# Experts of a mixture: the two products with the high weights as one 512-column product into a split PSUM bank

**Profile.** One profiled execution on the slowest core, in us unless ns is written; L12 is line 12 of the kernel. 1 busy time (PEld: TensorE's weight loads), 2 busy tenths in 40 slices (PEclk: granted clock), 3 DMA queues, 4 the chain that ended last, 5 costly groups with the idle time before them and its releaser, 6 DMA issues.

```text
span 767.2 us, 14413 instructions
## 1 busy us (share of the span) xinstructions
PE 740.7 (97%) x4809; PEld 664.8 (87%) x4810; DVE 603.7 (79%) x1015; ACT 463.9 (60%) x896; POOL 380.7 (50%) x347
## 2 busy tenths in 40 slices
PE   7899999999999987999999999989999999999996
PEld 4799999999999965999999999968888888888884
DVE  5788888888888978866656556899998887787775
ACT  5778888778887872222122221367787776777673
POOL 3767767776656307754332454953452332224222
PEclk9999999999999997999999999999999999999998
DMA  9411112111140049575755557410000000001001
GB/s 249 129 32 33 42 31 50 32 31 33 40 142 12 1 153 305 160 241 204 250 194 182 177 196 250 162 58 1 0 1 1 26 29 1 0 1 42 14 1 55
DMA packets 70149, 68.28 MB, mean 89 GB/s; under 512 B 31704, under 2 KB 55128, under 8 KB 70112
## 3 DMA queue, kind: packets, MB, share of 16 engines
q1 hardware_dynamic: 67104, 60.31, 25.5%
q0 software_dynamic: 2080, 7.29, 2.5%
q10 hardware_dynamic: 928, 0.23, 0.1%
HBM read 56.99 MB, written 10.83 MB: 88 GB/s over the span
## 4 chain that ended last, share of the span: by engine, by line
PE 85%; DVE 6%; ACT 2%; POOL 2%; DMA 2%; issue 2%; POOLq 0%; SPq 0%; DVEq 0%; ACTq 0%
PE PS L594 18%; PE PS L596 17%; PE PS L595 17%; PE PS L461 8%; PE PS L435 4%; PE PS L436 4%; PE PS L420 4%; PE PS L421 4%; PE PS L402 3%; PE PS L444 2%; DVE w_low L1188 2%; POOL xs_dram L1034 2%; PE PS L394 1%; PE PS L590 1%; ACT PR L746 1%
## 5 line engine op out<-in xcount | busy, mean ns | idle before, releaser
L963 POOL TENSOR_SCALAR w_high<-w_raw 128x1024 fp32r<-128x1024 f32 x80 | 104.5, 1328 | 89.4 <-DMA w_raw<-in_moe_w 76.9
L1061 POOL TENSOR_TENSOR HL<-U,HH 128x512 fp32r<-128x512 f32 x47 | 61.7, 1313 | 165.4 <-ACT HH L887 165.4
L1204 DVE TENSOR_TENSOR PTL<-PS,PTH 128x384 fp32r<-128x384 f32 x192 | 98.0, 552 | 32.0 <-ACT PTH L772 31.6
L772 ACT ACTIVATE PTH<-PS 128x384 fp32r<-128x384 f32 x192 | 83.7, 490 | 42.7 <-PE PS L461 42.0
L1188 DVE TENSOR_TENSOR w_low<-w_raw,w_high 128x1024 fp32r<-128x1024 f32 x75 | 106.7, 1452 | 1.2 <-issue 1.0
L1117 DVE TENSOR_REDUCE NM<-PS 128x1 f32<-128x768 f32 x96 | 90.9, 948 | 0.0
L746 ACT ACTIVATE PR<-PS,NM 128x768 f32<-128x768 f32 x96 | 87.2, 909 | 1.5 <-DVE NM L1117 1.5
L461 PE MATMUL PS<-consts,PR 128*128 128x128 f32 x576 | 80.6, 276 | 3.4 <-ACT PR L746 3.4
L594 PE MATMUL PS<-LX,w_high 128*128 128x512 f32 x192 | 74.8, 390 | 2.0 <-DVE U L1438 2.0
L594 PE MATMUL PS<-w_high,HH 128*128 128x512 f32 x192 | 74.9, 390 | 1.9 <-POOL HL L1061 1.3
L594 PE MATMUL PS<-XH,w_high 128*128 128x256 f32 x256 | 73.6, 287 | 1.6 <-DVE XL L1359 1.5
(11 more groups left out here) (223 smaller groups left out, 1941.7 us busy)
## 6 DMA issues: line engine op xcount, KB each, us to landing
w_raw<-in_moe_w SPq DMA_DIRECT2D x64, 512.0 KB, 6.7
xs<-xs_dram SPq DMA_DIRECT2D x8, 578.0 KB, 3.9
w_raw<-in_moe_w_in SPq DMA_DIRECT2D x8, 512.0 KB, 6.2
w_raw<-in_moe_w_out SPq DMA_DIRECT2D x8, 512.0 KB, 5.6
QK<-in_q SPq DMA_DIRECT2D x16, 192.0 KB, 3.2
V<-in_v SPq DMA_DIRECT2D x16, 192.0 KB, 2.4
QK<-in_k SPq DMA_DIRECT2D x15, 192.0 KB, 3.4
x_dram<-XO SPq DMA_DIRECT2D x1, 1728.0 KB, 7.3
```

The costliest lines, as they stand in the source:

```text
L772: nc.scalar.activation(PTH[grp][:, 3 * hf:3 * hf + 3, at:at + P], pt_bank[hf].rearrange("p (a q) -> p a q", a=3), ACT.Copy).then_inc(pth_d ...
L963: return nc.gpsimd.tensor_scalar(HIGH[par][:, p, :], RAW[par][:, p, :], 1.0, 0.0, ALU.mult, ALU.add)
L1061: nc.gpsimd.tensor_tensor(GL[:, s % 4, :], U[s % 2][:, :], GH[:, s % 4, :].bitcast(F32), ALU.subtract).then_inc(gl_done, 1)
L1204: nc.vector.tensor_tensor(PTL[i // GT][:, 3 * hf:3 * hf + 3, at:at + P], pt_bank[hf].rearrange("p (a q) -> p a q", a=3), PTH[i // GT][:, 3 ...
```

**Timings so far.**

- time, median of 3 runs: 769.49 us (769.21 to 770.04)
- profiled execution: its own time / its span: 769.21 us / 767.2 us
- PE busy over the span: 740.7 us (97%)
- DVE busy / ACT busy / POOL busy: 603.7 (79%) / 463.9 (60%) / 380.7 (50%)
- stage of the experts on PE (first product of XH to first product of LX): 299.3 to 494.5 us
- shares of PE L594, L595, L596 in the chain that ended last: 18%, 17%, 17%

**Task.**

```python
expert_idx = np.argmax(logits, axis=1)
for e in range(E):                                   # E = 8
    mask = expert_idx == e
    h = np.maximum(x[mask] @ w1[e], 0.0)             # 512 -> 1024
    out[mask] = gate_w[mask, None] * (h @ w2[e])     # 1024 -> 512
```

**Change tried.** The row operands' high and low parts become one tensor with a leading axis of 2 (XC, HC). For a unit, one product of the high weights takes both parts, 2 x 256 columns, and fills a bank: its left half receives high x high, its right half high x low. The product with the low weights stays 256 wide and adds to the left half. The halves are then added: ScalarE copies the right half to SBUF, VectorE adds it to the left half in PSUM; after that the high and low parts are made as before. The hidden units are handed over in five groups, 2, 2, 2, 1, 1. The result units are joined likewise. A unit takes a bank of its own, so banks are reused in another order: units 4 and 5 stand in the banks of the transposes, which move ahead of the fourth result unit; the result banks are 6, 7, 2, 3.

```diff
+            def joint_products(bank, wh, wl, both, first, last):
+
+                nc.tensor.matmul(PS[:, bank, :], wh, both, start=first, stop=False)
+                return nc.tensor.matmul(PS[:, bank, 0:CH], wl, both[:, 0, :], start=False, stop=last)
+
+            def unit(n, par, cs=range(KD)):
+
+                for c in cs:
+                    m = slice(c * CH + (n % 2) * P, c * CH + (n % 2 + 1) * P)
+                    last = joint_products(n % 6, HIGH[par][:, n // 2, m], LOW[par][:, n // 2, m], XC[:, :, c, :], c == 0, c == KD - 1)
                 return last
...
+                        pe.wait_ge(y_right, i + 1)
+                        unit(2, par)
+                        unit(3, par).then_inc(h_ps, 1)
+                        pe.wait_ge(w_low, 8 * e + 3)
+                        unit(4, par)
+                        unit(5, par).then_inc(h_ps, 1)
+                        pe.wait_ge(w_low, 8 * e + 4)
+
+                        pe.wait_ge(hl_done, PARTS5 * i + 1)
+                        unit(6, par).then_inc(h_ps, 1)
+                        unit(7, par).then_inc(h_ps, 1)
                         for dp in range(2):
-
-                            pe.wait_ge((y_dve, y_act)[dp], i + 1)
+                            if dp == 0:
+                                pe.wait_ge(y_left, i + 1)
                             for d in range(2):
-                                if dp == 1 and d == 0:
+                                if dp == 1 and d == 1:
                                     transposes(i + 1)
                                 for f in range(8):
-                                    if dp == 0 and d == 0 and f % 2 == 0:
-                                        pe.wait_ge(hl_done, 4 * i + f // 2 + 1)
-                                        pe.wait_ge(w_low, 8 * e + 5 + f // 2)
+                                    if dp == 0 and d == 0:
+                                        if f % 2 == 0 or f == 7:
+                                            pe.wait_ge(hl_done, PARTS5 * i + (f // 2 if f < 7 else 4) + 1)
+                                        if f % 2 == 0:
+                                            pe.wait_ge(w_low, 8 * e + 5 + f // 2)
                                     m = slice((f % 2) * DM + (2 * dp + d) * P, (f % 2) * DM + (2 * dp + d + 1) * P)
-                                    last = cut_products(PS[:, 6 + dp, d * CH:(d + 1) * CH], HIGH[par][:, 4 + f // 2, m],
-                                                        LOW[par][:, 4 + f // 2, m], HH[:, f, :], HL[:, f, :], f == 0, f == 7)
+                                    last = joint_products((6, 2)[dp] + d, HIGH[par][:, 4 + f // 2, m], LOW[par][:, 4 + f // 2, m],
+                                                          HC[:, :, f, :], f == 0, f == 7)
                             last.then_inc(y_ps, 1)
...
+                        def left_over(half):
+                            act.wait_ge(y_ps, 2 * i + 1 + half)
+                            b = (6, 2)[half]
+                            nc.scalar.activation(YT[:, 2 * half:2 * half + 2, bass.ds(column(off, lo, i), CH)],
+                                                 PS[:, b:b + 2, CH:2 * CH], ACT.Copy).then_inc(y_lo, 1)
+
+                        for n, units in map(group_of, range(PARTS5)):
+                            act.wait_ge(h_ps, PARTS5 * i + n + 1)
+                            nc.scalar.activation(lo_part(units), unit_banks(units, lo=True), ACT.Copy).then_inc(lo_copied, 1)
+                            act.wait_ge(h_sum, PARTS5 * i + n + 1)
+                            nc.scalar.activation(HH[:, units, :], unit_banks(units), ACT.Relu).then_inc(hh_done, 1)
 
                         scale_chunk(i + 1)
+                        act.wait_ge(rows_sent, 16 * NT)
+                        left_over(0)
                         act.wait_ge(xl_done, 2 * i + 2)
                         cut_chunk(i + 1)
...
+                        left_over(1)
...
+                def sums(n, units):
+                    dve.wait_ge(lo_copied, PARTS5 * i + n + 1)
+                    nc.vector.tensor_tensor(unit_banks(units), unit_banks(units), lo_part(units), ALU.add).then_inc(h_sum, 1)
+
+                def lows(n, units):
+                    dve.wait_ge(hh_done, PARTS5 * i + n + 1)
+                    nc.vector.scalar_tensor_tensor(HL[:, units, :], unit_banks(units), 0.0, HH[:, units, :].bitcast(F32),
                                                    ALU.max, ALU.subtract).then_inc(hl_done, 1)
...
+                for n in range(3):
+                    sums(*group_of(n))
+                    if e is not None:
+                        low_piece(e, par, 5 + n)
+                    lows(*group_of(n))
+                sums(*group_of(3))
+                lows(*group_of(3))
+                sums(*group_of(4))
+                lows(*group_of(4))
                 if e is not None:
                     for p in range(3):
                         low_piece(e + 1, 1 - par, p)
+                dve.wait_ge(rows_sent, 16 * NT)
+                results(0, y_left)
+                if e is not None:
+                    low_piece(e + 1, 1 - par, 3)
                 cut_chunk(i + 1)
                 if e is not None:
-                    for p in range(3, 5):
-                        low_piece(e + 1, 1 - par, p)
-                dve.wait_ge(rows_sent, 16 * NT)
-                dve.wait_ge(y_ps, 2 * i + 1)
-                nc.vector.tensor_copy(YT[:, 0:2, bass.ds(column(off, lo, i), CH)],
-                                      PS[:, 6, :].rearrange("p (a t) -> p a t", a=2)).then_inc(y_dve, 1)
+                    low_piece(e + 1, 1 - par, 4)
+                results(1, y_right)
```

More of the change, by code:

```diff
@@ L40 @@
 LAG = 3
+PARTS5 = 5
 ONE = 1.0 + 1e-6
@@ L164, in program @@
         RAW, LOW, HIGH = zip(slot0, slot1)
-        HH, HL = sb("HH", [P, 8, CH], F32R), sb("HL", [P, 8, CH], F32R)
-        with nc.sbuf_tensor("XH", [P, KD, CH], F32R) as XH, nc.sbuf_tensor("XL", [P, KD, CH], F32R) as XL:
+        HC = sb("HC", [P, 2, 8, CH], F32R)
+        HH, HL = HC[:, 0, :, :], HC[:, 1, :, :]
+        with nc.sbuf_tensor("XC", [P, 2, KD, CH], F32R) as XC:
             pass
+        XH, XL = XC[:, 0, :, :], XC[:, 1, :, :]
         LX = [sb(f"LX{i}", [P, KD, LC], F32R) for i in range(2)]
@@ L197, in program @@
         tx_done, xh_done, xl_done, h_ps = (sem(n) for n in ("tx_done", "xh_done", "xl_done", "h_ps"))
-        hh_done, hl_done, y_ps, y_act, y_dve = (sem(n) for n in ("hh_done", "hl_done", "y_ps", "y_act", "y_dve"))
+        lo_copied, y_lo, h_sum, hh_done, hl_done, y_ps, act_idle = (sem(n) for n in ("lo_copied", "y_lo", "h_sum", "hh_done", "hl_done", "y_ps", "act_idle"))
+        y_left, y_right = sem("y_left"), sem("y_right")
         yh_done, first_high, first_low, yl_done, g3_done, g4_done = (sem(n) for n in ("yh_done", "first_high", "first_low", "yl_done", "g3_done", "g4_done"))
@@ L235, in program, with group_of, unit_banks, lo_part @@
         GH, GL = (x[:, :, :].rearrange("p (g a) t -> p g (a t)", a=2) for x in (HH, HL))
+        def group_of(n):
+            return n, slice(2 * n, 2 * n + 2) if n < 3 else slice(n + 3, n + 4)
+        def unit_banks(units, lo=False):
+            b = units.start % 6
+            return PS[:, b:b + units.stop - units.start, CH:2 * CH] if lo else PS[:, b:b + units.stop - units.start, 0:CH]
+        def lo_part(units):
+            w = units.stop - units.start
+            return U[1][:, 0:w * CH].rearrange("p (a t) -> p a t", a=w)
         def own(x, c, k):
@@ L349, in used_up @@
                 end, = bounds(sp, e, (1,))
-                sp.wait_ge(h_ps, 4 * end)
+                sp.wait_ge(h_ps, PARTS5 * end)
                 return end
@@ L612, in _ @@
             pe.wait_ge(table_done, 1)
+            pe.wait_ge(act_idle, 1)
             with pe.Fori(0, E // 2) as ep:
@@ L621, in _ @@
                         pe.wait_ge(xl_done, 2 * i + 1)
[L622 to L627, removed]
+                        pe.wait_ge(w_low, 8 * e + 1)
+                        unit(0, par, range(2))
@@ new lines, in _ @@
+                        pe.wait_ge(xl_done, 2 * i + 2)
+                        unit(0, par, range(2, KD))
+                        unit(1, par).then_inc(h_ps, 1)
+                        pe.wait_ge(w_low, 8 * e + 2)
+                        pe.wait_ge(y_right, i + 1)
[4 more added lines that the diff above has]
+                        unit(5, par).then_inc(h_ps, 1)
@@ L645, in first_product @@
                 s = STEPS * c + j
+                if s == 2:
+                    pe.wait_ge(y_right, total + 1)
                 if j == 0 and not start:
@@ L682, in second_product @@
                         pe.wait_ge((o_act, o_dve)[t % 2], 2 * (c - 1) + t // 2 + 1)
-                    if j == 0 and start and t < 2:
-                        pe.wait_ge((y_dve, y_act)[t], total + 1)
+                    if j == 0 and start and t == 0:
+                        pe.wait_ge(y_left, total + 1)
```

(22 more changed lines are left out.)

**Effect.** Slower: a run takes 0.77% more time than it did.

The changed kernel takes 775.63 us (772.83 to 778.12, 6 runs) against 769.44 us (768.29 to 770.09, 6 runs): ratio 1.0077, 95% interval 1.0054 to 1.0100, so about 6 us slower. The prediction of 766.3 us (761.5 to 772) missed it.

What follows compares the result with a forecast made beforehand. The prediction took TensorE to bound the experts: at most 7.2 us saved by joint products, less 4 us of waits at the turn, gives about 3.2 us gained, 766.3 us, range 761.5 to 772.

Steps and rivals of the forecast that it cites:

- TensorE bounds the stage: Experts: TensorE is busy for all 20.00 us of a typical 20, VectorE for 11.55, so time follows what TensorE issues.
- VectorE's load: Experts: with the added sums for hidden and result units, VectorE carries about 20 us of a chunk's 23, mostly hidden.
- The saving per pair: Experts: three narrow products take 0.360 us, a wide and a narrow one 0.346; 512 x 0.014 = 7.2 us saved at most.
- The wait at the turn: From hidden to result units: unit 7 ready about 3.0 us after the products, wanted after 2.4; 0.5 us per chunk, 4 in all.
- strongest way to a loss: Experts: GpSimd-slowed pieces and queued sums, turn 1.2 us, next rows 0.2 us late; 773.5 us; chance of over 0.2% slower 0.30.
- The later transposes: Experts, after the turn: no wait, since the low parts end about 0.8 us before they are needed.
- The one stage that changes: The experts: the at most 7.2 us saved was placed in this stage alone.

**Why the prediction was wrong.**

It forecast 766.3 us, a gain of 7.2 us by shorter products less 4 us of waits (0.5 us in each of eight chunks). The runs gave a loss of 6.2 us. **The main cause is a wait of TensorE in every chunk, where hidden units end and result units begin: it costs 7.5 us in the experts' stage, more than the 4.6 us that the joint products give.** With the work of TensorE merely reordered there, so that the last hidden unit is wanted 13 pairs after the turn and not 7, the stage fell from 198.2 to 190.7 us and the kernel took 765.99 us, 9.6 us less than the changed kernel; with the copies and sums of the hidden units left out, the stage fell to 190.5 us without any reordering. The second cause, 3.1 us, is at the entry of the dense layer.

Three terms of the sum failed, none much smaller than the others: the waits cost 7.5 us and not 4, the pairs gave 4.6 at most and not 7.2, and the dense layer, at nothing in the sum, cost 3.1.

Point by point:

- **That TensorE bounds the stage: right.** With the waits gone every chunk after the first takes 23.49 us, what 64 pairs of 0.353 us and the transposes fill; before the change it was 24.0. VectorE's load, forecast at about 20 us of a chunk's 23, was 18.8 of 24.4 in the changed kernel (131.3 us busy from 327 to 498 us, seven chunks).
- **The saving per pair: half of it was there.** The sum took 0.360 for three narrow products and 0.226 + 0.120 = 0.346 for a pair, 0.014 x 512 = 7.2 us. The wide product's 0.226 us was read in the dense layer. In the experts the next product starts 0.230 to 0.241 us after a wide one, and a pair takes 0.3466 or 0.3533 us, by the stretch; with the order changed at the turn and in the kernel without sums, 0.353 in every chunk. (0.360 - 0.3533) x 512 is 3.4 us. Measured over the stage it was 4.6, of which 3.7 in the seven chunks after the first; in the first the kernel before also had a wait of 1.3 us of its own.
- **The wait at the turn: right place, right chain, wrong size.** The last unit's low part was forecast 3.0 us after the turn, with a wait of 0.5 us. In the chunk that begins at 374.9 us, the turn is at 386.2, that low part ends at 389.2 and TensorE's product starts 0.57 us late. What failed is that this was taken for every chunk. Four of the seven chunks after the first have one such wait and take 24.0 to 24.3 us, against 23.49 with the waits gone. The other three have three waits each and take 25.1 to 25.2. The idle time in the trace, 1.0 to 1.1 us in such a chunk, is less than the 1.6 to 1.7 us lost: it counts only from the modelled end of the product before, 0.16 us after the next could have started, and the product behind a waiting one starts 0.1 us late too. Such a chunk, its VectorE first (L1232 makes a weight piece, L1413 a low part), then its three products of TensorE that waited (idle before, us):

```profile
403.30 1.98 DVE L1232 TENSOR_TENSOR w_low<-w_raw,w_high 128x1024 fp32r<-128x1024 f32 x1
...
406.40 1.88 DVE L1232 TENSOR_TENSOR w_low<-w_raw,w_high 128x1024 fp32r<-128x1024 f32 x1
...
409.41 1.97 DVE L1232 TENSOR_TENSOR w_low<-w_raw,w_high 128x1024 fp32r<-128x1024 f32 x1
411.30 0.68 DVE L1413 SCALAR_TENSOR_TENSOR HC<-PS,HC 128x512 fp32r<-128x512 f32 x1
...
413.98 0.42 DVE L1413 SCALAR_TENSOR_TENSOR HC<-PS,HC 128x256 fp32r<-128x256 f32 x1 [0.45 <-ACT HC L910]
```

```profile
412.11 0.49 PE L618 MATMUL PS<-HC,w_high 128*128 128x512 f32 x1 [0.20 <-DVE HC L1413]
...
413.32 0.49 PE L618 MATMUL PS<-HC,w_high 128*128 128x512 f32 x1 [0.25 <-DVE HC L1413]
...
414.46 0.50 PE L618 MATMUL PS<-HC,w_high 128*128 128x512 f32 x1 [0.53 <-DVE HC L1413]
```

- **Why those chunks differ: the mean hid it.** A group of two hidden units takes TensorE 2.8 us; sum, weight piece and low part take VectorE about 0.60 us, the piece and 0.60. With the mean piece of 1.43 us that fits; with pieces of 1.9 to 2.0 us, as while GpSimd converts its own pieces, it is 3.1 to 3.2, and three groups in a row bring VectorE to the turn a further 1 us late (here the last two-unit low part ends 1.6 us after the turn, not 0.6). The mean itself hardly moved, 1.45 us in the changed kernel. That the slow pieces make the difference is read from the traces; no run changed the pieces in this stage. The prediction named pieces slowed by GpSimd as its strongest way to a loss, and gave it less weight than it had.
- **The later transposes: right.** In the seven chunks after the first TensorE waited nowhere for the next rows' low parts.
- **The dense layer: not in the sum at all.** "The one stage that changes" was taken for the only one whose time changes. The layer's first activation step stands on VectorE behind three weight pieces, and in both kernels TensorE stands still there. In the changed kernel two of these pieces fell wholly beside GpSimd's own subtractions, 3.4 us each, where before one did: 8.6 us for the three, not 6.8. TensorE then stood once for 3.9 us, where before it stood for 2.0 and, a little later, for 1.3. So the standing alone cost little (4.25 us between starts, against 2.38 and 1.73). The clock cost it: after the one long stop it was at 1.2 GHz for 6.8 us, which it wasn't before, and 14 products 0.43 us apart instead of 0.23 are 3.0 us. With the three pieces moved behind the first steps, the changed kernel took 770.96 us and the kernel before, with the same move, 767.81; the dense layer took 263.8 us in both, so that what is left between them, 3.15 us by the medians, lies ahead of it, in the experts.

The sum by the traces: 4.6 gained in the experts with the waits gone, 7.5 lost at the turns, 3.1 lost at the dense layer's entry, is 6.0 us slower, against 6.2 measured. The changed kernel's profiled execution also began its experts 0.8 us late; those of its variants did not, so this is not put down to the change. What stays open: whether the entry's bad meeting with GpSimd comes from the new order of VectorE's work at the end of the stage or only from the shift of the stage in time. The reordered kernel, whose gaps are gone, still spends 268.3 us in the dense layer, in another pattern (two stops, 2.6 and 2.5 us between starts, and 3.4 us at the lower clock). The kernel without the hidden units' copies and sums keeps the new order at the end of the stage and spends 265.9 us there, as much as the kernel before, with stops of 2.7 and 1.6 us and no time at the lower clock. So the new order alone doesn't bring the loss about.

**What to carry to other kernels.**

Cutting the count of matrix products by a third by widening some of them pays only what the distance of their starts shows at the very place; here it was 0.5 us of a chunk's 24.0, and it was bought with a longer chain of small steps between two dependent products. Lengthen the distance between making and using first: with the consumer's work woven, the same change was 0.5% faster than the kernel before. And when the helper engines are near full, take their durations from the crowded stretches and not from the mean. Look at the next stage's first waits too, and at the clock behind them.

**What the runs showed of the hardware.**

- VectorE and GpSimd hold each other up over the weight pieces. One of VectorE's subtractions of 128x1024 took 1.2 us with GpSimd idle, 2.06 beside GpSimd's one-input conversion and 3.4 beside its two-input subtraction, which itself took 2.4 us when VectorE did no piece beside it and 3.35 when it did; GpSimd's conversion went from 1.05 to 2.0 us. The sum of the two alone is close to what each takes together (1.2 + 1.05 for 2.06; 1.2 + 2.4 for 3.4). The Trainium skill, "SBUF — State Buffer", section "SBUF: two separate sides", says that the port pair of VectorE and GpSimd is taken whole, for a full instruction, also by a VectorE operation with two SBUF inputs, against a GpSimd operation that reads SBUF. The traces agree.
- The same pairs of products run in two rhythms, without any wait: distances of 230 and 117 ns throughout (0.347 us a pair), or a cycle of three pairs with 232 + 118, 241 + 120, 235 + 114 ns (0.353). In six of its eight chunks the changed kernel goes over from the slower one to the faster one at the transposes among the result units; the reordered kernel stays in the slower one. What picks the rhythm was not tried.
- Between starts of 256-wide products there are 0.120 us, of 512-wide ones 0.226 us: half the width saves 47% of the time, so there is little to win by width alone.
- At the dense layer's entry, stops of 2.38 and 1.73 us between TensorE's starts left the clock at 2.4 GHz in the kernel before, and so did stops of 2.69 and 1.64 us in the kernel without the hidden units' copies and sums. One of 4.25 us in the changed kernel was followed by 6.8 us at 1.2 GHz, and in the reordered kernel two stops of 2.6 and 2.5 us by 3.4 us.
- A wait of TensorE costs more than its idle time in the trace: with 0.41 us idle before it a product started 0.57 us late, and the next came 0.33 us after it, where 0.235 is usual.
